# Attention scores by one product per head on 64 partitions, in two PSUM banks shared with the turned probabilities

**Profiler page.** The page is one execution under the profiler, slowest core; times in us unless marked ns, Lnnn a source line. Parts: engine busy times, 40 slices in busy tenths (PEclk is TensorE's granted clock), DMA queues, the critical chain, the costliest instruction groups (busy, mean ns, idle before and its releaser), DMA issues.

```text
span 906.7 us, 13079 instructions
## 1 busy us (share of the span) xinstructions
PE 810.4 (89%) x4386; PEld 687.8 (76%) x4387; DVE 572.7 (63%) x1139; ACT 418.3 (46%) x946; POOL 328.5 (36%) x234
## 2 busy tenths in 40 slices
PE   2575677999999999999999999993999999999995
PEld 2464566888878887888788889973788888888884
DVE  5764455666676677667766843325667767767843
ACT  5536445666556655765676555461322111322100
POOL 4714644333243325333433322152440523542400
PEclk9998788999999999999999999996999999999999
DMA  9751010111121112111210030032826345636110
GB/s 327 257 168 39 22 38 29 44 44 44 44 79 44 45 43 81 49 61 32 84 52 23 12 117 1 1 129 83 334 93 222 129 137 185 202 111 230 37 47 23
DMA packets 32433, 84.88 MB, mean 94 GB/s; under 512 B 3744, under 2 KB 4544, under 8 KB 32384
## 3 DMA queue, kind: packets, MB, share of 16 engines
q1 hardware_dynamic: 17040, 42.52, 14.4%
q10 hardware_dynamic: 12224, 31.46, 10.1%
q0 software_dynamic: 3120, 10.26, 2.9%
HBM read 71.86 MB, written 12.37 MB: 93 GB/s over the span
## 4 chain that ended last, share of the span: by engine, by line
PE 79%; DVE 9%; ACT 6%; POOL 3%; issue 2%; DMA 1%; SPq 0%; DVEq 0%; POOLq 0%; ACTq 0%
PE ps_h L367 20%; PE acc L382 18%; PE ps_h L482 13%; PE acc L501 13%; PE ps_s L334 4%; PE ps_p L344 3%; DVE probs L709 2%; DVE sums_eps L705 2%; PE acc L490 2%; PE misc L351 2%; DVE u_sb L737 1%; PE misc L397 1%; ACT probs L589 1%; POOL w_lo L992 1%; PE misc L473 1%
## 5 line engine op out<-in xcount | busy, mean ns | idle before, releaser
L1002 POOL TENSOR_TENSOR g_lo<-u_sb,g_hi 128x384 fp32r<-128x384 f32 x96 | 98.6, 1028 | 290.8 <-DVE g_hi L748 290.7
L596 ACT ACTIVATE u_sb<-u_sb 128x384 f32<-128x384 f32 x96 | 50.4, 525 | 216.4 <-DVE u_sb L737 216.4
L382 PE MATMUL acc<-w_hi,g_hi 128*128 128x512 f32 x288 | 120.3, 418 | 27.9 <-POOL g_lo L1002 26.7
L367 PE MATMUL ps_h<-xT_hi,w_hi 128*128 128x384 f32 x384 | 133.6, 348 | 1.2 <-DVE xT_lo L731 1.2
L367 PE MATMUL ps_h<-xT_lo,w_hi 128*128 128x384 f32 x384 | 130.0, 339 | 0.0
L367 PE MATMUL ps_h<-xT_hi,w_lo 128*128 128x384 f32 x384 | 129.9, 338 | 0.0
L382 PE MATMUL acc<-w_hi,g_lo 128*128 128x512 f32 x288 | 117.8, 409 | 0.0
L382 PE MATMUL acc<-w_lo,g_hi 128*128 128x512 f32 x288 | 117.7, 409 | 0.0
L737 DVE TENSOR_SCALAR u_sb<-ps_h 128x384 f32<-128x384 f32 x96 | 53.5, 557 | 96.8 <-PE ps_h L367 96.8
L1039 POOL TENSOR_TENSOR w_lo<-stage,w_hi 128x1024 f32 (+1 forms) x32 | 75.7, 2395 | 34.8 <-ACT w_hi L550 25.1
L382 PEld LDWEIGHTS acc<-w_hi,g_hi 128*128 128x128 f32 x288 | 56.6, 197 | 40.0 <-issue 29.6
(11 more groups left out here) (163 smaller groups left out, 1746.9 us busy)
## 6 DMA issues: line engine op xcount, KB each, us to landing
stage<-in_pack SPq DMA_DIRECT2D x44, 480.0 KB, 3.4
stage<-in_w ACTq DMA_DIRECT2D x32, 512.0 KB, 4.2
stage_w<-in_w ACTq DMA_DIRECT2D x28, 512.0 KB, 4.1
x_row<-dispatched_x SPq DMA_DIRECT2D x22, 258.0 KB, 2.6
w_loaded<-in_w_in SPq DMA_DIRECT2D x8, 512.0 KB, 6.7
w_loaded<-in_w_out SPq DMA_DIRECT2D x8, 512.0 KB, 5.9
dispatched_x<-x2T SPq DMA_DIRECT2D x8, 258.0 KB, 5.4
stage_w<-in_w SPq DMA_DIRECT2D x4, 512.0 KB, 6.7
```

Source lines behind the costliest of these rows:

```text
L367: mm = pe.matmul(ps_h[f % 2][:, 0:CHUNK], w[:, o + k * PIECE:o + k * PIECE + P], x[:, c % 2, k, :], start=(k == 0 and w is w_hi and x is x ...
L382: mm = pe.matmul(acc[t][:, :], g[:, n % RING, t * P:(t + 1) * P], w[:, o:o + D], start=(f == 0 and g is g_hi and w is w_hi), stop=(f == NF ...
L596: nc.scalar.activation(u, u, ACT.Exp).then_inc(u_ready, 1)
L1002: nc.gpsimd.tensor_tensor(g_lo[:, n % RING, :], u_sb[:, n % RING, :], g_hi[:, n % RING, :].bitcast(F32), ALU.subtract).then_inc(g_lo_done, 1)
```

**Timings so far.**

| what | value |
|---|---|
| median of 3 runs | 908.69 us (906.49 to 909.42) |
| the profiled execution, its own time | 908.49 us |
| its span | 906.7 us |
| TensorE matmul busy | 810.4 us, 89% |
| TensorE weight loads busy (beside matmuls) | 687.8 us, 76% |
| VectorE, ScalarE, GpSimd busy | 572.7, 418.3, 328.5 us |
| mean granted TensorE clock | 0.966 |
| chain that ended last, share of TensorE | 79% |
| packed attention tiles | 44 loads of 480.0 KB, 3.4 us each from issue to landing |

**Reference program.**

```python
def _attn_ref(q, k, v):
    # q, k, v: (4, 8, 576, 64); window 32, dilation 4
    scores = scale * np.matmul(q, k.transpose(0, 1, 3, 2))
    ...
    masks = np.stack([mask_plain if h < H // 2 else mask_dil for h in range(H)], axis=0)
    scores = np.where(masks[None, :, :, :], scores, -1000000000.0)
    scores = scores - np.max(scores, axis=-1, keepdims=True)
    attn = np.exp(scores)
    attn = attn / (np.sum(attn, axis=-1, keepdims=True) + 1e-09)
    return np.matmul(attn, v).astype(np.float32)

def reference(**kwargs):
    ...
    x = np.ascontiguousarray(attn_out.transpose(0, 2, 1, 3)).reshape(B * S, H * D)
    x = _moe_ref(x=x, **moe_kwargs)      # (x @ w_in) gated, @ w_out
    return _moe2_ref(x=x, **moe2_kwargs) # top-1 of 8 experts
```

**Change tried.** Each head's scores are a product of their own: 64 partitions (the head's 64 dimensions), 96 queries as weights, 128 keys as moving columns. Even and odd heads lie on partitions 0 to 63 and 64 to 127, and write to two banks in turn. There are 12 products of 128 columns for a group in place of 6 of 256. The packed tile has 704 columns in place of 960, and the high and low parts 448 in place of 704. The mask tile is twice as wide. The turned probabilities no longer have a bank of their own, but lie behind the scores in the same two banks, so that scores of group G wait until the probabilities turned for group G - 2 were copied. The order of heads within a group follows (even heads first).

```diff
--- before.py
+++ after.py
@@ -34,8 +34,9 @@
 MASKED = -(2.0 ** 100)
 
 K_OFF = HG // 2 * QP
-V_OFF = K_OFF + HG * P
+V_OFF = K_OFF + HG // 2 * P
 PACK = V_OFF + HG * DH
+T_OFF = HG // 2 * P
 AHEAD = 4
 
 NF = FF // P
@@ -110,7 +111,7 @@
         qk_hi = sb("qk_hi", [P, V_OFF], F32R, phase1)
         probs = sb("probs", [QP, HG, P], F32, phase1)
         probsT = sb("probsT", [P, HG * QP], F32, phase1)
-        mask_sb = sb("mask_sb", [QP, KINDS, P], F32, phase1)
+        mask_sb = sb("mask_sb", [QP, KINDS, HG // 2 * P], F32, phase1)
         tri_sb = sb("tri_sb", [P, 2, P], F32, phase1)
         gate_sb = sb("gate_sb", [P, KD, 2 * NE], F32, phase1)
         neg_max = sb("neg_max", [QP, 2, HG], F32, phase1)
@@ -145,8 +146,8 @@
         phase2.close()
 
         ps_h = [ctx.enter_context(nc.psum_tensor(f"ps_h{i}", [P, 512], F32)) for i in range(2)]
-        ps_s = ctx.enter_context(nc.psum_tensor("ps_s", [P, HG, P], F32))
-        ps_p = ctx.enter_context(nc.psum_tensor("ps_p", [P, 512], F32))
+
+        ps_s = ctx.enter_context(nc.psum_tensor("ps_s", [P, 2, 512], F32))
         misc = ctx.enter_context(nc.psum_tensor("misc", [P, 512], F32))
         acc = [ctx.enter_context(nc.psum_tensor(f"acc{i}", [P, 512], F32)) for i in range(3)]
 
@@ -329,11 +330,16 @@
                 pe.wait_ge(qk_lo_done, G + 1)
                 if G > 0:
                     pe.wait_ge(masked, G)
+                if G > 1:
+
+                    pe.wait_ge(probsT_copied, G - 1)
                 for pair in range(HG // 2):
                     for q, k in ((hi, hi), (hi, lo), (lo, hi)):
-                        mm = pe.matmul(ps_s[0:QP, 2 * pair:2 * pair + 2, :], q[:, pair * QP:(pair + 1) * QP],
-                                       k[:, K_OFF + 2 * pair * P:K_OFF + 2 * (pair + 1) * P].rearrange("d (h k) -> d h k", h=2),
-                                       start=(q is hi and k is hi), stop=(q is lo), skip_group_check=True)
+                        for odd in range(2):
+                            d = slice(odd * DH, (odd + 1) * DH)
+                            mm = pe.matmul(ps_s[0:QP, odd, pair * P:(pair + 1) * P], q[d, pair * QP:(pair + 1) * QP],
+                                           k[d, K_OFF + pair * P:K_OFF + (pair + 1) * P],
+                                           start=(q is hi and k is hi), stop=(q is lo), skip_group_check=True)
                 mm.then_inc(scores_ready, 1)
 
             def turn_probs(G):
@@ -341,13 +347,14 @@
                 if G > 0:
                     pe.wait_ge(probsT_copied, G)
                 for h in range(HG):
-                    mm = pe.transpose(ps_p[:, h * QP:(h + 1) * QP], probs_place(G)[:, h, :], ident[0:QP, 0:QP])
+                    at = T_OFF + h % 2 * QP
+                    mm = pe.transpose(ps_s[:, h // 2, at:at + QP], probs_place(G)[:, h, :], ident[0:QP, 0:QP])
                 mm.then_inc(probsT_full, 1)
 
             def values(G, bank):
                 pe.wait_ge(probsT_copied, G + 1)
                 for h in range(HG):
-                    at, j = h % 2 * DH, h // 2
+                    at, j = h // 2 * DH, h % 2
                     mm = pe.matmul(bank[at:at + DH, j * P:j * P + QP],
                                    group_place(qkv, w_loaded, G)[:, V_OFF + h * DH:V_OFF + (h + 1) * DH],
                                    probsT[:, h * QP:(h + 1) * QP], start=True, stop=True, skip_group_check=True)
@@ -457,7 +464,7 @@
                 gemm2(last, f)
 
             pe.wait_ge(ranks_read, last)
-            spare = [misc, ps_p, ps_s[:, :, :].rearrange("p h k -> p (h k)")]
+            spare = [misc, ps_s[:, 0, :], ps_s[:, 1, :]]
             for t in range(NT):
                 turn_rows(last, t, spare[t])
             pe.wait_ge(g_done, NCHUNK * NF)
@@ -659,7 +666,7 @@
             w1_hi(0)
             for t in range(NT):
                 copy_rows(last, t)
-            for t, bank in enumerate([misc, ps_p, ps_s[:, :, :].rearrange("p h k -> p (h k)")]):
+            for t, bank in enumerate([misc, ps_s[:, 0, :], ps_s[:, 1, :]]):
                 copy_x2T(last, t, bank)
             soft(last)
             w2_hi(0)
@@ -692,8 +699,9 @@
             def mask_scores(G):
                 dve.wait_ge(scores_ready, G + 1)
                 m = mask_of(G)
-                nc.vector.scalar_tensor_tensor(out=probs_place(G), in0=ps_s[0:QP, :, :], scalar=SCALE,
-                                               in1=mask_sb[:, m:m + 1, :].to_broadcast([QP, HG, P]),
+                nc.vector.scalar_tensor_tensor(out=probs_place(G).rearrange("q (o j) k -> q o (j k)", o=2),
+                                               in0=ps_s[0:QP, :, 0:T_OFF], scalar=SCALE,
+                                               in1=mask_sb[:, m:m + 1, :].to_broadcast([QP, 2, HG // 2 * P]),
                                                op0=ALU.mult, op1=ALU.add).then_inc(masked, 1)
                 dve.wait_ge(masked, G + 1)
                 nc.vector.tensor_reduce(neg_max[:, G % 2, :], probs_place(G), AX.X, ALU.max, negate=True
@@ -712,7 +720,7 @@
 
             def copy_probsT(G):
                 dve.wait_ge(probsT_full, G + 1)
-                nc.vector.tensor_copy(probsT[:, :], ps_p[:, 0:HG * QP]).then_inc(probsT_copied, 1)
+                nc.vector.tensor_copy(probsT[:, :].rearrange("k (o n) -> k o n", o=2), ps_s[:, :, T_OFF:T_OFF + HG // 2 * QP]).then_inc(probsT_copied, 1)
 
             def split_x(G, bank):
                 par, g = G // NG % 2, G % NG
@@ -1097,11 +1105,13 @@
                 kt = qt[0] + DIL * (col - WINDOW)
                 k_seq = np.full(P, q_seq[0])
         there = kt >= 0
-        for h in range(HG):
-            lo = (h % 2) * DH
-            pack[G, lo:lo + DH, h // 2 * QP:(h // 2 + 1) * QP] = q[q_seq, h0 + h, qt].T
-            pack[G, lo:lo + DH, K_OFF + h * P + col[there]] = k[k_seq[there], h0 + h, kt[there]]
-            pack[G, col[there], V_OFF + h * DH:V_OFF + (h + 1) * DH] = v[k_seq[there], h0 + h, kt[there]]
+        for s in range(HG):
+
+            odd, j = s // 2, s % 2
+            h, d = h0 + 2 * j + odd, slice(odd * DH, (odd + 1) * DH)
+            pack[G, d, j * QP:(j + 1) * QP] = q[q_seq, h, qt].T
+            pack[G, d, K_OFF + j * P + col[there]] = k[k_seq[there], h, kt[there]]
+            pack[G, col[there], V_OFF + s * DH:V_OFF + (s + 1) * DH] = v[k_seq[there], h, kt[there]]
     return pack.reshape(-1, PACK)
 
 
@@ -1109,7 +1119,7 @@
     p, c = np.arange(QP)[:, None], np.arange(P)[None, :]
     seen = (c > p) & (c <= p + WINDOW)
     ends = S // DIL - CHUNK // DIL
-    masks = np.stack([np.where(m, 0.0, MASKED) for m in
+    masks = np.stack([np.tile(np.where(m, 0.0, MASKED), HG // 2) for m in
                       (seen & (c >= WINDOW), seen & ((p < ends) | (c >= WINDOW + ends)), seen)]).astype(np.float32)
     t = np.arange(P)
     tri = np.stack([t[:, None] < t[None, :], np.ones((P, P))]).astype(np.float32)
```

**Estimate beforehand.** The prediction took TensorE to set the pace in the rounds. From 908.7 us it added 12 for weight loads and 2 for the prologue, about 923 us, and predicted 922 us, range 899 to 945.

**Outcome.** New time over old: 0.9883, so faster.

The changed kernel takes 897.97 us (median of 4 runs, 895.84 to 898.46) against 907.78 us before (4 runs): ratio 0.9883, 95% interval 0.9864 to 0.9903. A change under 2% counts as the same time here; the prediction gave that a chance of 0.10, and 0.58 to slower. The profiled span went from 906.7 to 896.7 us.

A forecast was written before the change was run, and what follows sets the result against it.

The forecast's parts named there:

- +2: Prologue: +5 us for the wait and longer scores, -3 us for smaller splits and loads, as entered in the sum.
- The splits are worth nothing in the rounds: Rounds: smaller GpSimd and ScalarE splits, 448 columns from 704, gain nothing because those engines idle.
- slack in which a wait could hide: Prologue: VectorE is held elsewhere in the same group, by a 1.72 us addition, so some of the new wait hides.
- TensorE sets the pace: Rounds: TensorE is busy 77.34 of 80 us, other engines have room, so how long scores hold TensorE counts.
- Twelve loads in place of six: Rounds: each of twelve score products needs its own 96-column load, 0.3 us more per group, +12 us over 39 groups.
- The price: Scores in the rounds: an unhidden 96-column weight load costs an estimated 0.083 us, scaled from 0.11 us for 128 columns.
- The rival: Even and odd heads run at once: 8 us back in rounds, 2 us gained in prologue, 899 us; faster had 0.32.
- The new wait in the prologue and its offsets: Prologue, 7 groups: +5 us for scores awaiting the probabilities' copy and running longer, -3 us for smaller splits and loads.
- the +5: Prologue, 7 groups: +5 us for the wait on the copy of turned probabilities and the longer scores.
- the -3: Prologue, 7 groups: -3 us for GpSimd's and ScalarE's smaller splits and the smaller packed loads.
- Short fp32r products: Score products: short ones might run at a fraction of the streaming rate; no size, but the range is longer above.

**Why the kernel became faster, and where the prediction was wrong.**

The main cause is GpSimd's shorter subtraction, not the score products. GpSimd makes the low parts of queries and keys of each group, 1.71 us for 704 columns before and 1.15 us for 448 columns after. VectorE's first step of normalising the probabilities, an addition on 4 numbers, stood behind it: 0.95 us in the mean in the rounds before, 0.31 us after. Where it was held (28 of 32 times before, 12 of 32 after), it ended 0.02 to 0.04 us after a GpSimd instruction. TensorE, which has nothing else in its order to do at that point, waited 19.2 us for the probabilities between 160 and 600 us before, and 5.0 us after (waits of its weight loads, which products still running hide in part). With the whole change made but tiles and splits left wide, the kernel took 913.24 us, not 897.97, and rounds 1 to 4 took 354.2 us, as before the change (354.4). With the GpSimd subtraction alone cut to 448 columns, in the kernel before, the time fell from 908.59 to 902.86 us and those rounds took 347.8 us (348.0 with the change). At an equal clock that is, by estimate, some 8 of the 10 us that these rounds gained; the narrower rounding on ScalarE, the smaller loads and the score products share the rest.

The prediction was 922 us, with a range of 899 to 945, and slower as the likeliest side. Two of its steps failed: it charged the rounds 12 us for twelve weight loads, and it put the smaller splits at nothing there. Neither alone turns the sign: with the loads right and the splits at nothing its sum would have been about 1 us slower than before (-1 and +2), with the splits right and the loads at +12 about 8 us slower (+12, +2 and -6). Point by point:

- "The splits are worth nothing in the rounds, where those engines idle." **This step failed**: rounds 1 to 4 gained 6.4 us, nearly all by it. GpSimd was idle two thirds of the time, but its instruction sat on VectorE's way exactly when TensorE needed VectorE. A row of the prologue already showed it (an addition on 4 numbers of 1.72 us), but it was taken as slack in which a wait could hide, and not looked for in the rounds. In 80 us of the rounds, TensorE busy 77.34 us was read as "TensorE sets the pace"; in 2.4 of the 2.7 us left its products waited for the probabilities, and the 6 us over four rounds came from there.
- Twelve loads in place of six cost 0.3 us more per group, +12 us over 39 groups. **This step failed too, and by more: the term is about -1 us.** The price was right: twelve serial products of full height, each with its own load, started 0.085 us apart, took 0.28 us more per group (1.07 against 0.79 us) and the kernel to 920.97 us. (The prediction's 0.68 us for the old six ran only to the start of the sixth.) But the overlap was wrong: the halves load and multiply beside each other, two products in 0.085 us. The prediction had this only as its rival. By the Trainium skill, "TensorE: Matmul & The Clock Gate", section "Measured speedup vs the span model": each further tile of the array adds about 4 ns of issue to the span of a pack of products; the trace agrees (the odd half starts 3 to 4 ns behind the even one).
- The rival ("0.2 us less per group, 8 us back, 899 us"): its time was nearly met, at 897.97 us, by luck, as its sum was not. Its mechanism is real, and the products are quicker by 0.14 us up to the next one (0.79 to 0.655 us), but the next, full-height load no longer hides under them. From the first score to the second MLP product it is 1.015 us before and 0.993 us after, about 1 us for all groups. With everything of the change but the smaller tiles and splits, rounds 1 to 4 took 354.2 us (354.4 before): the quicker products gave nothing that shows.
- The new wait in the prologue and its offsets, +5 and -3 us: the wait alone, added to the kernel before, cost 4.3 us in the prologue (58.8 to 63.1 us; the kernel 912.77 against 908.86). With the new products as well the prologue ends at 61.8 us, with GpSimd's subtraction narrow at 58.9 us, with rounding and loads narrow too at 57.3 us. So the +5 was 3.0 us and the -3 was -4.5 us: the prologue ended 1.5 us earlier and not 2 us later.
- Short fp32r products might run at a fraction of the streaming rate: not seen. 128 columns behind a 96-column load cost 0.085 us, and the price of the load (an estimated 0.083 us) accounts for that.

The sum of the change by the two traces: prologue -1.5, round 0 -0.3, rounds 1 to 4 -6.4, round 5 and dispatch -1.8, experts 0, together -10.0 us. The -1.8 us is mostly luck and not the change's work: round 5 holds no attention, and before, but not after, a half-speed stretch of 3.4 us fell into it. Rounds 1 to 4 have the reverse, 10.2 us at half speed against 3.4 us, so at an equal clock they would have gained some 10 us (an estimate, at half the length of each stretch). Each of these stretches begins within 1.0 us of the end of a batch of gate products (24 products of 16 columns). Why one batch brings a fall and the next doesn't stays open, and whether the change makes falls more frequent was not tested.

**What to carry to other kernels.**

Before calling an engine's work free because the engine idles, look at what other engines' small instructions do while it runs: an instruction that takes several times its usual length names the one that it stands behind. Split a tile only as wide as it is read: here 256 columns fewer in GpSimd's subtraction took 5.7 us off the kernel. When products of half height (64 partitions) replace full ones, count to the second full product after them, since the first one's load comes out into the open.

**What the runs showed of the hardware.**

- Two fp32r products of 64 partitions, 96 weight columns and 128 moving columns, on the two halves of the array and into two banks, take 0.085 us together, loads included; one of 128 partitions takes the same 0.085 us alone, in the rounds. The load seems to set this: a load of 128 columns with 16 columns behind it took 0.111 us, which scales to 0.083 us for 96, while 256 columns stream in at most 0.117 us, so 128 in an estimated 0.06 us. In the prologue the distance is 0.160 us in both cases. There products of 256 columns start 0.213 us apart, against 0.117 us in the rounds: the spacing is that of the lower clock (1.2 GHz), though the clock column of the profile reads 1.00 for the prologue.
- The halves don't keep program order between them. With three products of one half written ahead of three of the other, the fourth started 10 ns after the first, and the kernel took 898.93 us, as with the order alternating (897.97).
- A full-height load after half-height products does not start until late: 0.17 us after the last of them started, together with its own product, where a full-height load after full-height products started 0.12 us ahead of its product.
- VectorE's addition on 96 partitions by 4 numbers took 0.155 us undisturbed. Where a GpSimd instruction held it, it ended 0.02 to 0.04 us after that one. The mean in the rounds is 0.95 us with GpSimd's subtraction of 704 columns (1.70 us long) and 0.31 us with that of 448 (1.15 us).
- A stretch at half speed costs TensorE half its length. With the same instructions the experts took 280.0 us with 10.3 us of it, 283.2 us with 17.0 us, and 286.5 us with 23.6 us. This spreads the times of one kernel: the ten runs with the narrow subtraction in the kernel before went from 900.03 us (mean clock 0.964) to 908.61 us (0.958), and by these clocks some 6 of the 8.6 us are the clock's (an estimate: the share not granted, times the span). The profile of that kernel is the slowest of the ten.
- Between 160 and 600 us the clock fell only at the end of a batch of 24 products of 16 columns, from 0.1 us before its end to 1.0 us after it, in all eight traces, and stayed at half speed for 3.4 us each time. TensorE shows as busy without a gap up to the fall in the kernels before and after.
